# Means of k on VectorE, q transposed two tiles ahead, row sums in PSUM, and the y runs of layer 2 dealt 4, 4, 7, 7, 7, 7

**Trace summary.** The page is one execution under the profiler, slowest core; times in us unless marked ns, Lnnn a source line. Parts: engine busy times, 40 slices in busy tenths (PEclk is TensorE's granted clock), DMA queues, the critical chain, the costliest instruction groups (busy, mean ns, idle before and its releaser), DMA issues.

```text
span 1676.7 us, 22779 instructions
## 1 busy us (share of the span) xinstructions
PE 1664.1 (99%) x8397; PEld 1425.8 (85%) x8397; DVE 871.0 (52%) x1414; ACT 663.6 (40%) x1234; POOL 246.9 (15%) x373
## 2 busy tenths in 40 slices
PE   8999999999999999999999999999999999999999
PEld 7788888888888888888888889889988989889988
DVE  7656464364454554644354666445446446446443
ACT  4432222222222222222234666545545545545544
POOL 4513012011020020200033652000000000000000
PEclk9999999999999999999999999999999999999999
DMA  9333112021121121210222644544544634644541
GB/s 223 87 76 88 20 51 54 7 68 40 39 63 34 24 57 38 65 32 13 64 63 94 241 142 152 189 120 120 190 118 120 194 114 120 195 116 123 155 117 63
DMA packets 166766, 163.00 MB, mean 97 GB/s; under 512 B 86080, under 2 KB 102464, under 8 KB 166656
## 3 DMA queue, kind: packets, MB, share of 16 engines
q1 hardware_dynamic: 161136, 143.46, 30.6%
q0 software_dynamic: 5520, 18.09, 2.9%
HBM read 127.93 MB, written 33.55 MB: 96 GB/s over the span
## 4 chain that ended last, share of the span: by engine, by line
PE 98%; DVE 1%; ACT 0%; DMA 0%; issue 0%; SPq 0%; ACTq 0%
PE y_banks L743 8%; PE h_banks L724 8%; PE y_banks L744 8%; PE y_banks L745 8%; PE h_banks L725 8%; PE h_banks L729 8%; PE h_banks L778 7%; PE h_banks L777 7%; PE h_banks L780 7%; PE y_banks L805 5%; PE y_banks L807 5%; PE y_banks L803 5%; PE a_banks L803 3%; PE a_banks L805 3%; PE a_banks L807 3%; PE a_banks L669 2%
## 5 line engine op out<-in xcount | busy, mean ns | idle before, releaser
L951 DVE TENSOR_TENSOR act_buf<-h_banks,act_buf 128x512 f32<-128x512 f32 x144 | 99.5, 691 | 354.0 <-ACT act_buf L1181 353.9
L1181 ACT ACTIVATE act_buf<-h_banks 128x512 f32<-128x512 f32 x144 | 86.1, 598 | 457.4 <-PE h_banks L729 457.4
L743 PE MATMUL y_banks<-g_hi,wo_hi 128*128 128x512 f32 x576 | 229.8, 399 | 0.0
L724 PE MATMUL h_banks<-x_hi,wi_hi 128*128 128x512 f32 x576 | 228.3, 396 | 0.0
L777 PE MATMUL h_banks<-c_hi,w_ring 128*128 128x384 f32 x672 | 225.9, 336 | 1.1 <-DVE h L1029 1.1
L778 PE MATMUL h_banks<-c_hi,w_ring 128*128 128x384 f32 x672 | 225.8, 336 | 0.0
L744 PE MATMUL y_banks<-g_lo,wo_hi 128*128 128x512 f32 x576 | 225.1, 391 | 0.0
L745 PE MATMUL y_banks<-g_hi,wo_lo 128*128 128x512 f32 x576 | 225.1, 391 | 0.0
L725 PE MATMUL h_banks<-x_hi,wi_lo 128*128 128x512 f32 x576 | 224.8, 390 | 0.0
L780 PE MATMUL h_banks<-c_lo,w_ring 128*128 128x384 f32 x672 | 171.0, 335 | 0.0
L1035 DVE SCALAR_TENSOR_TENSOR r<-h,r 128x384 f32<-128x384 f32 x144 | 87.2, 606 | 133.2 <-ACT r L1248 133.2
(11 more groups left out here) (178 smaller groups left out, 2658.2 us busy)
## 6 DMA issues: line engine op xcount, KB each, us to landing
w_ring<-w_sums SPq DMA_DIRECT2D x280, 256.0 KB, 2.7
w_sums<-w_ring SPq DMA_DIRECT2D x56, 256.0 KB, 2.0
x_raw<-x_scratch SPq DMA_DIRECT2D x6, 1536.0 KB, 8.1
x_scratch<-y_buf POOLq DMA_DIRECT2D x32, 256.0 KB, 2.8
ring<-in_q SPq DMA_DIRECT2D x496, 16.0 KB, 1.9
ring<-in_moe_w_out SPq DMA_DIRECT2D x29, 256.0 KB
ring<-in_k SPq DMA_DIRECT2D x48, 144.0 KB
ring<-in_v SPq DMA_DIRECT2D x48, 144.0 KB
```

The source lines that it names most:

```text
L724: e.matmul(bank, wi_hi[:, f, c, :], x_hi[:, n % 2, c, :], start=c == 0, stop=False)
L743: e.matmul(y_ps[m], wo_hi[:, f, part], hi, start=first, stop=False)
```

**Old kernel.**

- median of 3 runs: 1681.37 us (1677.91 to 1681.71)
- profiled execution, its own time: 1678.53 us
- span of the profile: 1676.7 us
- TensorE busy: 1664.1 us (99% of the span)
- VectorE / ScalarE / GpSimd busy: 871.0 / 663.6 / 246.9 us
- chain that ended last: TensorE 98%, VectorE 1%
- first 20 us: TensorE 16.07 us busy, VectorE 12.44, granted clock 1.00, DMA share 0.88
- 20 to 30 us: TensorE 8.12, VectorE 9.09, clock 1.00, DMA share 0.98
- 40 to 50 us: TensorE 7.58, VectorE 9.93, clock 0.97, DMA share 0.42
- 1650 to 1677 us: TensorE 23.42, clock 1.00

**Computes.**

```python
B, H, S, D = 8, 8, 576, 64                     # Sp = S // 8 = 72
k_p = k.reshape(B, H, Sp, 8, D).mean(axis=3)
v_p = v.reshape(B, H, Sp, 8, D).mean(axis=3)
scores = np.matmul(q, k_p.transpose(0, 1, 3, 2)) / np.sqrt(D)
scores = scores - scores.max(-1, keepdims=True)
attn = np.exp(scores)
attn = attn / (attn.sum(-1, keepdims=True) + 1e-09)
x = np.matmul(attn, v_p).transpose(0, 2, 1, 3).reshape(B * S, H * D)   # 4608 x 512

h = x @ moe_w_in                               # 512 x 2048
x = (h - np.tanh(h)) @ moe_w_out               # 2048 x 512

h = x @ moe2_w_in
g = np.where(h >= 1, h, np.where(h <= -1, 0, (h + 1) ** 2 / 4))
out = g @ moe2_w_out
```

**Change tried.** Batch 0: seven of the eight k heads are summed on VectorE and only the last by TensorE; `transpose_k(0)` has a fourth, half-wide transpose for the seventh head. Tile 1's q is loaded before the first v and transposed before tile 0's scores. In `normalise` the row sums, and the small scaling of them, are written to PSUM instead of SBUF; only the reciprocal goes to SBUF. The third tile's probabilities get a place of their own instead of half of kT, so that both halves of kT are cleared at the start and `clear_kT` is gone. The first of batch 1's k sums moves ahead of the last `rest_of_x`, the second and third follow it, four `warm` matmuls are dropped, and the other five sums are in slots 1, 3, 5, 6 and 7; `transpose_k(1)` and tile 4 start in slot 8 instead of 7, tiles 5 and 6 one slot later, and tile 7 stays in slot 25. The v sums of batch 1 begin two slots later. Layer 2: the runs of y matmuls between the products of a group are 4, 4, 7, 7, 7, 7 instead of 4, 4, 7, 4, 10, 7, and in the first group `form_h12` stands before the third `activate`.

```diff
@@ -80,12 +80,13 @@
         y_flat = y_buf[:, :, :].rearrange("p m n -> p (m n)")
+        third_prob = put("third_prob", WI + 32768 + 6 * 2048, [P, H, SP])
         first_pT, first_prob = put("first_pT", G, [P, 2, NT]), put("first_prob", G + 4096, [P, H, SP])
...
                 y_flat[:, 2 * NT:2 * NT + H * SP].rearrange("p (h s) -> p h s", h=H),
-                kT[:, 1, :, :, :].rearrange("p m i s -> p (m i) s"),
+                third_prob[:, :, :],
                 first_prob[:, :, :]]
@@ -213,18 +214,17 @@
             n, j = divmod(t, TPB)
-            return 7 + 6 * j if n == 1 else 2 * FC * (n - 1) + 3 + 7 * j
-
-        at(7, "transpose_k", 1)
-        for h, slot in enumerate((1, 3, 4, 5, 6, 6), 2):
+            return (8, 14, 20, 25)[j] if n == 1 else 2 * FC * (n - 1) + 3 + 7 * j
+
+        at(8, "transpose_k", 1)
+        for h, slot in enumerate((1, 3, 5, 6, 7), 3):
             at(slot, "pool_k", 1, h)
         at(2, "split_w_in", 0, 4)
-        at(2, "split_w_out", 0, 1)
-        at(3, "clear_kT")
-        at(4, "split_w_out", 0, 2)
+        at(4, "split_w_out", 0, 1)
+        at(5, "split_w_out", 0, 2)
         at(5, "split_w_in", 0, 5)
         for h in range(H):
-            at(h + 4, "pool_v", 1, h)
+            at(h + 6, "pool_v", 1, h)
         for t in range(TPB, TILES):
@@ -272,10 +272,10 @@
         then("transpose_q", 0)
+        then("transpose_q", 1)
         then("scores", 0)
...
             then("pool_v", 0, h)
-        then("transpose_q", 1)
         then("exponentials", 0)
@@ -304,14 +304,14 @@
         then("rest_of_x", 1)
-        then("warm", 4)
         then("attend", 3)
         then("rest_of_x", 2)
+        then("pool_k", 1, 0)
         then("rest_of_x", 3)
         then("split_w_in", 0, 2)
+        for h in (1, 2):
+            then("pool_k", 1, h)
         then("split_w_out", 0, 0)
-        for h in range(2):
-            then("pool_k", 1, h)
         then("split_w_in", 0, 3)
@@ -331,7 +331,7 @@
 
-        K_BY_TENSOR = {(0, h) for h in range(H - 2, H)}
+        K_BY_TENSOR = {(0, H - 1)}
         V_BY_TENSOR = 2
@@ -342,7 +342,7 @@
             if (b, h) in K_BY_TENSOR:
-                return s_kq, h - H + 3
+                return s_kq, 1
             return s_kp, b * H + h + 1 - (len(K_BY_TENSOR) if b else 0)
@@ -387,8 +387,8 @@
 
-        first_loads = [("pool_k", (0, h)) for h in range(H)] + [("transpose_q", (0,)), ("pool_v", (0, 0))]
-        first_loads += [("transpose_q", (1,)), ("pool_v", (0, 1)), ("transpose_q", (2,)), ("pool_v", (0, 2)), ("transpose_q", (3,))]
+        first_loads = [("pool_k", (0, h)) for h in range(H)] + [("transpose_q", (0,)), ("transpose_q", (1,))]
+        first_loads += [("pool_v", (0, 0)), ("pool_v", (0, 1)), ("transpose_q", (2,)), ("pool_v", (0, 2)), ("transpose_q", (3,))]
         first_loads += [("pool_v", (0, h)) for h in (6, 7, 3, 4, 5)] + [("split_w_in", (0, f)) for f in range(3)]
@@ -614,13 +614,14 @@
                 bank = a_ps[0][:, 1, :]
-                e.wait_ge(*k_pooled(b, H - 1 if b else H - 3))
+                e.wait_ge(*k_pooled(b, H - 1 if b else H - 2))
                 if b > 0:
...
                         e.wait_ge(s_x_lo, k_after(b))
-                for m in range(PAIRS if b else PAIRS - 1):
-                    i = e.transpose(bank[:, m * SP:(m + 1) * SP], k_pool[b][:, m * P:(m + 1) * P], ident[0:SP, 0:SP])
+                for m in range(PAIRS):
+                    n = P if b or m < PAIRS - 1 else D
+                    i = e.transpose(bank[0:n, m * SP:(m + 1) * SP], k_pool[b][:, m * P:m * P + n], ident[0:SP, 0:SP])
                 i.then_inc(s_kT_ps, 1)
@@ -840,9 +841,9 @@
                 product(g, 4)
-                add_y2(g - 1, 15, 19)
+                add_y2(g - 1, 15, 22)
                 product(g, 5)
-                add_y2(g - 1, 19, 29)
+                add_y2(g - 1, 22, 29)
                 product(g, 6)
@@ -870,10 +871,6 @@
                     s_kT, 1)
-
-            def clear_kT():
-                e.wait_ge(s_pT_ps, 2 * TPB)
-                e.memset(kT[:, 1, :, :, :], 0.0).then_inc(s_kT_zero, 1)
 
@@ -892,15 +889,15 @@
             def normalise(t):
-                rows, e3 = row_sum[:, t % 2, :], prob[set_of(t)]
+                sums, rows, e3 = a_ps[set_of(t)][:, 0, HH * SP:HH * SP + H], row_sum[:, t % 2, :], prob[set_of(t)]
                 both = a_ps[set_of(t)][:, :, 0:HH * SP].rearrange("p i (h s) -> p i h s", h=HH)
...
                 e.wait_ge(s_exp, t + 1)
-                e.reduce_sum(halves, both, AX.X).then_inc(s_sum, 1)
+                e.reduce_sum(sums.rearrange("p (i h) -> p i h", i=2), both, AX.X).then_inc(s_sum, 1)
                 e.wait_ge(s_sum, 3 * t + 1)
-                e.tensor_scalar(rows, rows, 1e-9, float(POOL), ALU.add, ALU.mult).then_inc(s_sum, 1)
+                e.tensor_scalar(sums, sums, 1e-9, float(POOL), ALU.add, ALU.mult).then_inc(s_sum, 1)
                 e.wait_ge(s_sum, 3 * t + 2)
-                e.reciprocal(rows, rows).then_inc(s_sum, 1)
+                e.reciprocal(rows, sums).then_inc(s_sum, 1)
                 e.wait_ge(s_sum, 3 * t + 3)
@@ -1040,12 +1037,12 @@
 
-            part = {"pool_k": pool_k, "transpose_k": transpose_k, "clear_kT": clear_kT, "shuffle_q": shuffle_q,
+            part = {"pool_k": pool_k, "transpose_k": transpose_k, "shuffle_q": shuffle_q,
                     "exponentials": exponentials, "normalise": normalise, "transpose_p": transpose_p, "rest_of_x": rest_of_x,
...
             e.memset(half[:, 0:1], 0.5).then_inc(s_half, 1)
-            e.memset(kT[:, 0, :, :, :], 0.0).then_inc(s_kT_zero, 1)
+            e.memset(kT[:, :, :, :, :], 0.0).then_inc(s_kT_zero, 1)
             for stage, args in order:
@@ -1082,8 +1079,11 @@
                     x_sum(sblk + 1, 2)
+                if g == 0:
+                    form_h12(g)
                 activate(g, 2)
-                form_h12(g)
+                if g:
+                    form_h12(g)
                 rest_of_g(g, 1)
@@ -1104,7 +1104,7 @@
                 else:
-                    e.wait_ge(s_kT_zero, b + 1)
+                    e.wait_ge(s_kT_zero, 1)
                 for par in range(2 if b else 1):
```

**After the run.** Run time stayed within half a per cent, down by 0.35%.

The changed kernel takes 1673.03 us (median of 9 runs, 1672.18 to 1679.02), the kernel before 1681.29 us beside it (median of 9, 1677.91 to 1683.82). The two medians are 8.3 us apart. The ratio of the two kernels, estimated from all these runs and not from the medians alone, is 0.9965, 95% interval [0.9954, 0.9977]: 5.9 us less, [3.9, 7.7]. The gain is thus about 0.35%, and its interval reaches down to 0.23%. Two later runs, of 5930 us (a variant) and of 8711 us (the kernel before), several times as long as all others, are left out of all that follows. The profiled execution took 1675.53 us with a span of 1673.7 us, so it is one of the longer ones of the changed kernel, as the profiled execution of before (1678.53 us) was one of the shorter ones. Their difference, 3.0 us of span, is therefore less than the gain of the medians.

A forecast was written before the change was run, and what follows sets the result against it. TensorE, busy 99% of the span, was taken as the bound, so only its waits and lost clock could be won back: 1.5 + 1.9 + 1.4 + 0.7 = 5.5 us off 1681.4 gives 1675.9 us, range 1671.5 to 1680.5.

The forecast's parts named there:

- the prelude: Before layer 1: closed VectorE hole, row sums in PSUM and four dropped warm matmuls, 0.5 us each, 1.5 us gained.
- the wait: TensorE's wait for batch 1's k sums: 2.4 us shrinks to 0.5 us, 1.9 us gained.
- the clock: Behind the wait for batch 1's k sums: granted clock, 0.86 for 10 us, should hold, another 1.4 us gained.
- layer 2: First group of layer 2: the 1.1 us wait for h12 loses most of an activate ahead of it, 0.7 us.
- the two terms of 0.5 us: Prelude: second tile's q transposed beforehand closes VectorE's hole; last tile's row-sum scaling in PSUM is not held up; 0.5 us each.
- the third: Prelude: dropping four warm matmuls, 0.61 us, that stand ahead of the last attention product gains 0.5 us.
- a delay by q's transfer: Prelude: q now waits for its transfer and may delay the first tile's scores; the hole's gain was counted as 0.5 us.
- the 3.3 us put on this one wait: Wait for batch 1's k sums: 1.9 us from shortening it and 1.4 us from the clock behind it.
- The way to slower: Layer 2: seven matmuls, not ten, before the last product; h22 0.3 us late in 47 groups adds 14 us; slower, chance 0.05.

The follow-up runs named there:

- the prelude part alone: Kernel before with seven means on VectorE, q of two tiles first and row sums in PSUM; dealing and layer 2 as before: ratio 0.9991 [0.9980, 1.0002].
- the dealing alone: Kernel before with only batch 1's k sums, transposes, tiles, v sums and weight splits moved, kT cleared early, four warm matmuls dropped: ratio 0.9985 [0.9976, 0.9995].

**Why the prediction was right in its sum and wrong in some of its steps.**

The measured time, 1673.0 us, lies in the predicted range of 1671.5 to 1680.5, 2.9 us under the 1675.9 us forecast; the gain, 5.9 us by the ratio of 0.9965, is close to the 5.5 us forecast. By its terms the runs show about 1.6 us for the prelude (forecast 1.5), 0.2 to 0.8 us for the wait (1.9), about 0.9 us for the clock (1.4) and 1.2 us for layer 2 (0.7), some 4 to 4.5 us together. So the right sum is partly luck: a wait counted much too high is made up in part by layer 2 counted too low, and for the rest by a comparison in which the kernel before, as its times suggest, was seldom at full clock. The time that the forecast started from, 1681.4 us, was itself the median of three runs of which two were over 3 us above every run of the kernel before at full clock (1675.5 to 1677.8 us).

**The main cause.** Among runs whose granted clock never fell, the kernel before takes 1677.0 us (17 runs) and the changed one 1672.7 us (12 runs): 4.2 us of the gain is there, and it is work that TensorE starts earlier. Two traces at full clock split it, the one of the kernel before with only its layer 2 changed and the second one of the changed kernel. Up to the first product of layer 2 they take 914.3 and 911.8 us, 2.5 us less by the prelude and the dealing of the second batch's (batch 1's) attention work. Of this, 2.1 us is there at the first matmul of layer 1 (33.45 and 31.36 us), and 0.4 us comes from a shorter wait for the k sums (2.1 and 1.6 us). Layer 2 itself went from 761.0 to 759.8 us, 1.2 us less, with the old and the new runs of y. The two traces thus show 3.7 us; the profiled run of the changed kernel was 0.7 us above its median at full clock. The rest of the gain is the clock, which lies at 1.2 GHz for a few us behind the wait in some runs: it stayed at 1.000 in 12 of 15 runs of the changed kernel and in 17 of 45 of the kernel before, and taking all runs, not only these, widens the difference of the medians from 4.2 to 5.1 us. In the comparison that gave 8.3 us between the medians none of the nine runs of the kernel before was under 1677.9 us, so few or none were at full clock; the clock's part was probably larger there; no clock record of those runs shows it. The three parts of the change, each put alone into the kernel before, gave ratios of 0.9987, 0.9985 and 0.9991 (0.13, 0.15 and 0.09%, intervals of about 0.1% each side), which sum to 0.37%; the whole gave 0.38% beside the same runs of the kernel before.

**The prelude, forecast 1.5 us: right.** The first matmul of layer 1 starts at 31.4 us instead of 33.0. The parts fit too: with the prelude part alone it started 1.0 us earlier, for the two terms of 0.5 us, and with the dealing alone, which drops the four warm matmuls, 0.6 us earlier, for the third. These starts are single traces, and two with the same prelude differ by up to 0.5 us (32.97 and 33.45 us). The hole in VectorE's chain closed (0.6 us). The first tile's maxima started at 13.60 us after 13.30, but traces with the old order of loads have them from 13.30 to 13.84 us, so a delay by q's transfer, which had been feared, doesn't show. The scaling of 8 sums for each of 128 rows took 0.71 us beside GpSimd's weight split in the kernel before:

```profile
25.98 1.26 POOL L1366 TENSOR_TENSOR wi_lo<-ring,wi_hi 128x512 fp32r<-128x512 f32 x1 [2.58 <-ACT wi_hi L1161]
26.56 0.71 DVE L901 TENSOR_SCALAR row_sum<-row_sum 128x8 f32<-128x8 f32 x1
```

It ended (27.27 us) just after the split did (27.24). With its operands in PSUM it took 0.17 us beside the same split. It fits the lock that the Trainium skill describes in SBUF — State Buffer, section "Who interferes with whom": a VectorE instruction in a two-port mode, which a tensor_scalar can enter, and a GpSimd instruction contend for a shared pair of SBUF ports, and whichever issues first holds it for its whole instruction while the other is blocked. By that section a VectorE instruction with at most one SBUF input and outside these modes does not contend. The traces agree: over all 36 tiles the scaling took 0.24 us in the mean with the sums in SBUF (kernel before) and 0.17 us with them in PSUM (changed kernel). The seventh mean on VectorE gained nothing that shows: the k transposes of the first batch began at 10.7 us after 10.5. But the earlier prelude is worth little alone, 0.9991 [0.9980, 1.0002]: in its trace TensorE waited 2.8 us instead of 2.4 for the k sums, as a VectorE instruction (the low part of g) was stretched by 0.45 us more beside GpSimd.

**The wait for batch 1's k sums, forecast to shrink from 2.4 to 0.5 us: wrong.** TensorE can transpose the means of k of batch 1 only when VectorE has made the last of their sums. The forecast set a y step of twelve matmuls ahead of the wait (2.7 us) and one sum and the clearing of kT fewer in VectorE's queue against one more step's work there, and kept 0.5 us. The wait is 2.2 us in one trace and 1.6 in the other, so it returned 0.2 to 0.8 us and not 1.9. Counted from the first matmul of layer 1, the sums were ready after 16.3 us in the kernel before and after 18.9 and 18.2 us in the changed one: of the 2.7 us that the y step buys, 2.6 and 1.9 went to sums that came later. The forecast weighed amounts of work, as if VectorE were never idle and each instruction always took the same time. In the kernel before VectorE is indeed hardly idle ahead of the last sum (9.93 us of work from 40 to 50 us). But in the changed kernel the last sum stands behind form_h (h less its tanh) and split_g (the low part of g) of a later step, in a queue that keeps its order. VectorE in the second trace of the changed kernel:

```profile
45.90 0.69 DVE L948 TENSOR_TENSOR act_buf<-h_banks,act_buf 128x512 f32<-128x512 f32 x1 [0.90 <-ACT act_buf L1181]
46.51 2.09 DVE L953 TENSOR_TENSOR g_lo<-act_buf,g_hi 128x512 fp32r<-128x512 f32 x1
48.53 1.01 DVE L865 TENSOR_REDUCE prob<-k_wait 72x64 f32<-72x512 f32 x1
```

and GpSimd and TensorE beside it:

```profile
46.77 1.29 POOL L1366 TENSOR_TENSOR wi_lo<-ring,wi_hi 128x512 fp32r<-128x512 f32 x1
...
49.59 0.47 PE L624 MATMUL a_banks<-ident,prob 72*128 72x72 f32 x4 [1.64 <-DVE prob L865]
```

VectorE sat idle for 0.90 us until tanh of that step was done, which in turn waits for TensorE; then the low part of g took 2.09 us, where the median of its 144 instances is 0.68, and ended after GpSimd's split of a weight; then came the sum. From the end of TensorE's matmuls for that h (45.2 us) to the transposes it is 4.4 us, and only the y step of 2.7 us stood in between. The wait is what is left, 1.6 us. The 1.4 us lost to the stretched instruction is nearly all of it; that it would vanish without the stretch is an estimate from these rows and was not tried. In the first trace the low part of g took 0.68 us, but a transfer came late: ScalarE waited 2.99 us for a block of w_out, and VectorE's queue with it. With the transposes one slot later, behind another twelve matmuls, the wait was gone, at 1671.3 us (5 runs).

**The clock, forecast 1.4 us for a wait cut short: right in kind, wrong as a certainty.** I had read one trace as if the clock always fell behind a wait of 2.4 us. It is a matter of how often. With the prelude part alone it stayed up behind 2.8 us in the profiled run, the only one of 12, and in the changed kernel it fell behind 2.2. But with the transposes put one slot (half a step of layer 1) earlier, which made the wait 4.3 us, it was under 1.000 in 12 of 12 runs and the time went back to 1679.0 us; with no wait, in none of 5. Of the 3.3 us put on this one wait, its shortening gave at most 0.8 us, and the rarer falls of the clock about 0.9 us of the median (5.1 less 4.2). One fall is not all of it: in the traces it cost 1.7 us (3.4 us at half clock) in the kernel before and 2.6 us in the one with the wait of 4.3 us (6.8 us at half clock, of which TensorE worked 5.2), while 7 of 45 runs of the kernel before have a mean clock of 0.997 or less, which is some 10 us at half clock by my estimate (0.003 of 1677 us, times two). None of these was profiled, so where their clock fell is open.

**Layer 2, forecast 0.7 us: low.** The wait of 1.1 us for h12, a part of the first group's h, became one of 0.4 us for ScalarE's copy of a y bank, as counted, but layer 2 as a whole is 1.2 us shorter, and the 0.5 us between are in no wait that the profile lists. The forecast put the new runs of y at nothing because they remove no recorded wait. The two edits were not run apart, but the traces tell them apart: with the k-th product matmul of one trace set against the k-th of the other, counted from the first, the changed kernel leads by 1.1 us where the wait for h12 was, by 0.4 us right behind the wait for the copy, before any of the new runs, and by 1.1 us at the last of the 672 matmuls of line L778. So the moved form_h12 gave about 0.4 us and the new runs of y about 0.7, some 0.015 us for each of the 48 groups; the traces with the old layer 2 stay within 0.1 us of each other by the same count. What those 0.015 us are is open.

**The way to slower, 14 us by a late h22 (another part of h, which VectorE makes for the last product of a group): did not happen.** With seven instead of ten matmuls ahead of the last product, TensorE has no wait for h22 in any group.

**What to carry to other kernels.**

Where a consumer waits at the end of an in-order queue, don't compare sums of busy time: follow the last producer back to what it stands behind, here an activation that itself hangs on the waiting engine, and ask whether the consumer can be moved behind more of its own work. A wait of TensorE can cost more than its length, as the clock may fall behind it (with a wait of 4.3 us in 12 of 12 runs, with none in none of 5), and this shows in the share of runs and not in one trace: look at the clock of every run, and compare the runs at full clock first. A change that removes no wait on record can still shorten a stretch, so line up the same instructions of two traces. An earlier start is worth only what the next wait doesn't take back, so test parts of a change alone and together.

**What the runs showed of the hardware.**

The clock can fall well after the idle time that goes with it. In the first trace of the changed kernel TensorE was back at work at 50.3 us, ran at 1.00, and the granted clock fell at about 51.8 us, for some 3.4 us. In the trace of before TensorE was idle from 46.8 to 49.25 us, and the clock fell at about 49.4 us, just after work resumed, and also for 3.4 us:

```profile
49.00:50.00 1.00, 0.75 (x6) 0.75 (x7) 1.00 (x3) 0.05 (x1) 0.92 (x2) 0.69 0.59 174
50.00:51.00 1.00, 1.00 (x6) 0.90 (x5) 0.39 (x1) 0.95 (x3) 1.00 (x2) 0.50 0.00 0
```

With the wait of 4.3 us (45.1 to 49.4 us) it fell at 47.8 us, inside the wait, and stayed down for 6.8 us. A wait of 2.1 to 2.8 us was followed by a fall in some runs and by none in others. The Trainium skill, TensorE: Matmul & The Clock Gate, section "What's actually happening", says that the block which watches TensorE's activity runs freely and isn't set back by the kernel's start, so that the point of a change moves from run to run; that fits 28 of 45 runs of one and the same kernel showing a lowered clock, though no run here shows that this is the reason. How a given length of wait turns into a share of runs with a lowered clock was measured at seven kernels only: none of 5 runs with no wait, 3 of 15 at 1.6 and 2.2 us (two traces), 2 of 12 at 1.6, 5 of 11 at 2.1, 28 of 45 at 2.4, 11 of 12 at 2.8 and 12 of 12 at 4.3.

A VectorE instruction of 128x512 elements with both inputs in SBUF took 2.09 us in one case while GpSimd was splitting a weight, with 0.68 us as the median of 144; GpSimd's next instruction (a step of a v sum, 72x256) took 1.17 us where the same one took 0.74 us 3 us before. The edit that takes the row sums out of SBUF cured this for a tiny instruction (0.71 to 0.17 us), and in that trace the large one is most of what the wait hangs on.
